# Building the first tile's convolution on TensorE and in PSUM in a fused conv + two-FFN kernel

**Trace summary.** The page is one execution under the profiler, slowest core; times in us unless marked ns, Lnnn a source line. Parts: engine busy times, 40 slices in busy tenths (PEclk is TensorE's granted clock), DMA queues, the critical chain, the costliest instruction groups (busy, mean ns, idle before and its releaser), DMA issues.

```text
span 2325.4 us, 48316 instructions
## 1 busy us (share of the span) xinstructions
PE 2279.8 (98%) x19460; PEld 1838.0 (79%) x19460; DVE 1760.8 (76%) x1862; ACT 1320.3 (57%) x1608; POOL 63.3 (3%) x55
## 2 busy tenths in 40 slices
PE   3999999999999999999999999999999999999998
PEld 3788888888888888888888888888888888888887
DVE  7777877777877778777778777787777777777865
ACT  3555555555655555555555556555555556565554
POOL 8200000000000000000000000000000000000000
PEclk9999999999999999999999999999999999999999
DMA  6100000000000000000000000000000000000000
GB/s 141 23 8 11 16 16 16 16 0 16 16 16 16 9 7 16 16 16 16 0 16 16 16 16 11 4 16 16 16 16 0 16 16 16 16 14 2 7 8 15
DMA packets 243242, 37.10 MB, mean 16 GB/s; under 512 B 237072, under 2 KB 241168, under 8 KB 243216
## 3 DMA queue, kind: packets, MB, share of 16 engines
q1 hardware_dynamic: 241104, 36.47, 8.9%
q10 hardware_dynamic: 2112, 0.26, 0.1%
HBM read 24.12 MB, written 12.58 MB: 16 GB/s over the span
## 4 chain that ended last, share of the span: by engine, by line
PE 97%; DVE 2%; ACT 0%; issue 0%; DMA 0%; SPq 0%; DVEq 0%
PE py L343 30%; PE ph L309 25%; PE ph L322 20%; PE py L354 20%; DVE conv L648 1%; PE py L345 1%; PE ph L311 0%; PE py L356 0%; DVE g_lo L612 0%; DVE g L603 0%; PE ph L324 0%; DMA x_squares<-in_x 0%; DVE a_rest L624 0%; ACT act L430 0%; DVE x_turn L636 0%
## 5 line engine op out<-in xcount | busy, mean ns | idle before, releaser
L430 ACT ACTIVATE act<-ph 128x1024 f32<-128x1024 f32 x512 | 521.0, 1018 | 639.5 <-PE ph L324 639.5
L612 DVE TENSOR_TENSOR g_lo<-g,g_hi 128x1024 fp32r<-128x1024 f32 x512 | 630.9, 1232 | 77.8 <-ACT g_hi L424 72.2
L343 PE MATMUL py<-g_hi,wout 64*128 64x512 f32 x2048 | 559.5, 393 | 0.4 <-DVE g_lo L612 0.4
L345 PE MATMUL py<-g_hi,wout 64*128 64x512 f32 x2048 | 559.5, 393 | 0.0
L605 DVE SCALAR_TENSOR_TENSOR g<-ph,act 128x1024 f32<-128x1024 f32 x256 | 312.7, 1221 | 233.4 <-ACT act L430 233.4
L343 PEld LDWEIGHTS py<-g_hi,wout 64*128 64x128 f32 x2048 | 379.1, 185 | 92.8 <-DVE g_lo L612 0.8
L603 DVE TENSOR_TENSOR g<-ph,act 128x1024 f32<-128x1024 f32 x256 | 312.4, 1220 | 182.1 <-ACT act L430 182.1
L424 ACT ACTIVATE g_hi<-g 128x1024 fp32r<-128x1024 f32 x256 | 271.3, 1060 | 281.0 <-DVE g L603 279.0
L345 PEld LDWEIGHTS py<-g_hi,wout 64*128 64x128 f32 x2048 | 379.1, 185 | 0.3
L309 PE MATMUL ph<-a_hi,win 64*128 64x512 f32 x1024 | 323.0, 395 | 33.1 <-DVE a_rest L624 23.1
L311 PE MATMUL ph<-a_hi,win 64*128 64x512 f32 x1024 | 323.0, 395 | 0.0
(11 more groups left out here) (78 smaller groups left out, 5366.4 us busy)
## 6 DMA issues: line engine op xcount, KB each, us to landing
x_squares<-in_x SPq DMA_DIRECT2D x252, 64.0 KB, 2.3
out_y<-raw_in SPq DMA_DIRECT2D x192, 64.0 KB, 1.8
raw_out<-in_moe_w_out SPq DMA_DIRECT2D x8, 384.0 KB, 4.7
raw_in<-in_moe_w_in SPq DMA_DIRECT2D x8, 256.0 KB, 3.5
raw_in<-in_moe_w_in SPq DMA_DIRECT2D x16, 128.0 KB, 4.0
x_squares<-in_x ACTq DMA_DIRECT2D x4, 64.0 KB, 2.8
taps_raw<-in_weight SPq DMA_DIRECT2D x1, 0.2 KB
```

The lines of the kernel that those rows point to most:

```text
L343: mm_0 = nc.tensor.matmul(py[:, 0], w[low, f, col:col + P], g_part[low, s, toks], start=first and i == 0, stop=final and i == 5)
L345: mm_1 = nc.tensor.matmul(py[:, 1], w[high, f, col:col + P], g_part[high, s, toks], start=first and i == 0, stop=final and i == 5)
L430: nc.scalar.activation(act[:, j % 2], src, ACT.Relu if layer else ACT.Tanh).then_inc(act_ready, 1)
L612: nc.vector.tensor_tensor(g_lo[:, j % G_BUFS], g[:, j % 2], g_hi[:, j % G_BUFS].bitcast(F32), ALU.subtract).then_inc(g_lo_ready, 1)
```

**Starting point.**

- median of 3 executions: 2326.25 us (2326.09 to 2330.57)
- profiled execution's own time: 2327.25 us
- its span in the trace: 2325.4 us
- TensorE (PE) busy: 2279.8 us, 98%
- VectorE (DVE) busy: 1760.8 us, 76%
- ScalarE (ACT) busy: 1320.3 us, 57%
- GpSimd (POOL) busy: 63.3 us, 3%
- PE's share of the chain that ended last: 97%

**Reference program.**

```python
# x: (4, 4096, 192), weight: (8, 7), w_in: (192, 2048), w_out: (2048, 192)
w = softmax(weight, axis=-1)
x_pad = concatenate([zeros((B, 6, D)), x], axis=1)
x = einsum('hk,bskhg->bshg', w, windows of 7 of x_pad).reshape(B * S, D)
h = x @ w_in_1;                g = h - tanh(h);   x = g @ w_out_1
h = maximum(x @ w_in_2, 0.0);  out = (h * h) @ w_out_2
```

**Patch.** It concerns the first two tiles; the loop over the others is as it was.

- GpSimd builds a 128x128 unit diagonal and multiplies it by each of the seven rest taps. TensorE convolves the first tile's rest channels with these seven float32 matrices, in PSUM (`py[:, 1]`), instead of VectorE.
- The main channels of the first tile, and of the second up to its last tap, add up in PSUM (`py[:, 0]` and `py[:, 2]`) instead of SBUF.
- TensorE's first two steps start when the main operands are split (`in_split` 1), and take the pieces of rest after.
- VectorE does the second tile's main taps ahead of its rest taps, five of them before the first `make_g`, and at most one in most steps; the two first `make_g` follow each other.
- The loads of the first rest channels are issued behind the exponential; main and rest loads have semaphores of their own; GpSimd holds the second layer's weights back until given steps are done.

```diff
+        first_main, first_rest_sum, second_main = py[:, 0], py[:, 1], py[:, 2]
+        square, taps_square = g[:, 1, taps * P:(taps + 1) * P], g[:, 1, 0:taps * P].rearrange("p (k c) -> p k c", k=taps)
...
         # gpsimd
+            nc.gpsimd.memset(square, 1.0).then_inc(square_ready, 1)
+            for done, sign in ((1, 1), (2, -1)):
+                pool.wait_ge(square_ready, done)
+                nc.gpsimd.affine_select(out=square, in_=square, compare_op=ALU.is_ge, fill=0.0, base=0,
+                                        pattern=[[sign, P]], channel_multiplier=-sign).then_inc(square_ready, 1)
+            pool.wait_ge(square_ready, 3)
+            pool.wait_ge(taps_ready, 1)
+            nc.gpsimd.tensor_tensor(taps_square, square.unsqueeze(1).to_broadcast([P, taps, P]),
+                                    taps_of[:, 1, :].unsqueeze(2).to_broadcast([P, taps, P]),
+                                    ALU.mult).then_inc(taps_square_ready, 1)
+            steps_made = {4: 4, 5: 7, 6: 10, 7: 12}
             for n in range(2 * quarters):
+                if n in steps_made:
+                    pool.wait_ge(g_ready, steps_made[n])
...
         # tensor
+            def first_of_hidden():
+                pe.wait_ge(weights_ready, 1)
+                pe.wait_ge(in_split, 1)
+                w, main, rest = win[0], pieces(0)[:3], pieces(0)[3:]
+                for j in range(2):
+                    for i, (part, moving) in enumerate(main):
+                        mm_0 = nc.tensor.matmul(ph[:, j, 0], w[low, part, columns(j, 0)], moving[low, :],
+                                                start=i == 0, stop=False)
...
+                pe.wait_ge(in_split, 2)
...
             pe.wait_ge(taps_ready, 1)
-            for two in range(0, steps, 2):
+            pe.wait_ge(taps_square_ready, 1)
+            pe.wait_ge(x_copied, 2)
+            pe.wait_ge(x_turned, 2)
+            for k in range(taps):
+                mm = nc.tensor.matmul(first_rest_sum, taps_square[:, k, :], x_turn[:, 1, k:k + TILE],
+                                      start=k == 0, stop=k == taps - 1)
+            mm.then_inc(first_rest, 1)
+            first_of_hidden()
+            for two in range(2, steps, 2):
...
         # scalar
-            for k in range(P // SQUARE):
-                load_square(sc, 0, 1, k, P + (k * SQUARE) % REST)
             sc.wait_ge(taps_step, 2)
             nc.scalar.activation(taps_exp[:], taps_soft[:], ACT.Exp,
                                  accum_out=taps_stat[:, 1:2]).then_inc(taps_step, 1)
+            for k in range(P // SQUARE):
+                load_square(sc, 0, 1, k, P + (k * SQUARE) % REST)
...
-            copy_x_main(0)
-
+            copy_x(0)
             first_weights(0)
-            copy_x_rest(0)
             first_weights(1)
             round_in_main(0)
             copy_x_main(1)
             round_in_rest(0)
-            for j in range(steps):
+            copy_x_rest(1)
+            for j in range(2):
+                nonlinear(0, j, j)
+            for j in range(2):
+                round_g(0, j, j)
+            for j in range(2, steps):
...
         # vector
             turn_x(0, 0)
             turn_x(0, 1)
-            conv_steps(0, range(N_CONV // 2 + 1))
-            low_main(0, conv, in_rounded, in_split, 0)
+            conv_steps(0, range(taps - 1))
+            low_main(0, first_main, in_rounded, in_split, 0)
             turn_x(1, 0)
-            conv_steps(0, range(N_CONV // 2 + 1, N_CONV))
-            low_rest(0, conv, in_rounded, in_split, 0)
+            conv_steps(1, range(2))
+            low_rest(0, first_rest_sum, in_rounded, in_split, 0)
             turn_x(1, 1)
-            conv_steps(1, range(1))
-            for j in range(steps):
+            conv_steps(1, range(2, 5))
+            for j in range(2):
+                make_g(0, j, j)
+            low_g(0, 0)
+            conv_steps(1, range(5, 6))
+            low_g(1, 1)
+            for j in range(2, steps):
                 if j == 7:
                     low_operands(0, conv, in_rounded, in_split, 1)
+                if j < 4:
+                    ve.wait_ge(g_lo_ready, j - 1)
                 make_g(0, j, j)
-                if 2 <= j < 7:
-                    conv_steps(1, range(2 * j - 2 - (j == 2), 2 * j))
+                if j < 7:
+                    conv_steps(1, range(j + 4, j + 5 + (j == 6)))
                 low_g(j, j)
```

More of the change, by code:

```diff
@@ L155, in conv_ffn_ffn @@
         weights_ready = sem("weights_ready")
-        x_loaded = sem("x_loaded")
+        x_loaded = [sem("x_main_loaded"), sem("x_rest_loaded")]
+        square_ready = sem("square_ready")
+        taps_square_ready = sem("taps_square_ready")
+        first_rest = sem("first_rest")
+        first_cross = sem("first_cross")
         x_turned = sem("x_turned")
@@ L182, in conv_ffn_ffn, with conv_before, copied_before, swap_of @@
         g_used = sem("g_used")
-        N_COPIED, N_CONV, N_X = 4, 2 * (taps - 1), 2 * (P // SQUARE) * DMA
+        N_COPIED, N_CONV, N_X = 4, 2 * (taps - 1), (P // SQUARE) * DMA
         N_Y = channels // SQUARE * DMA
         low, high = slice(0, REST), slice(REST, P)
+        first_main, first_rest_sum, second_main = py[:, 0], py[:, 1], py[:, 2]
+        square, taps_square = g[:, 1, taps * P:(taps + 1) * P], g[:, 1, 0:taps * P].rearrange("p (k c) -> p k c", k=taps)
+        assert (taps + 1) * P == PER_STEP * TILE
+        def conv_before(t):
+            return 0 if isinstance(t, int) and t == 0 else N_CONV * t - (taps - 1)
+        def copied_before(t):
+            return 0 if isinstance(t, int) and t == 0 else N_COPIED * t - 1
+        def swap_of(t):
+            return conv[:, 1] if isinstance(t, int) and t == 0 else mid_swap
         block = ctx.enter_context(nc.Block())
@@ L192, in load_square @@
             dst = x_squares[k * SQUARE:(k + 1) * SQUARE, part].rearrange("p (s d) -> p s d", d=SQUARE)
-            queue.dma_start(dst, rows).then_inc(x_loaded, DMA)
+            queue.dma_start(dst, rows).then_inc(x_loaded[part], DMA)
         @block.sync
@@ L327, in into_hidden_b @@
                 mm_0.then_inc(h_ready, 1)
+            def first_of_hidden():
[6 more added lines that the diff above has]
+                                                start=i == 0, stop=False)
+                        mm_1 = nc.tensor.matmul(ph[:, j, 1], w[high, part, columns(j, 1)], moving[high, :],
+                                                start=i == 0, stop=False)
+                    mm_0.then_inc(h_half, 1)
+                    mm_1.then_inc(h_half, 1)
+                for j in range(2):
+                    pe.wait_ge(h_half, 2 * j + 2)
+                    for part, moving in main:
+                        nc.tensor.matmul(ph[:, j, 1], w[low, part, columns(j, 1)], moving[low, :],
+                                         start=False, stop=False)
+                        nc.tensor.matmul(ph[:, j, 0], w[high, part, columns(j, 0)], moving[high, :],
+                                         start=False, stop=False)
+                pe.wait_ge(in_split, 2)
+                for j in range(2):
+                    part, moving = rest[0]
+                    mm_1 = nc.tensor.matmul(ph[:, j, 1], w[low, part, columns(j, 1)], moving[low, :],
+                                            start=False, stop=False)
+                    mm_0 = nc.tensor.matmul(ph[:, j, 0], w[high, part, columns(j, 0)], moving[high, :],
+                                            start=False, stop=False)
+                    mm_1.then_inc(first_cross, 1)
+                    mm_0.then_inc(first_cross, 1)
+                for j in range(2):
+                    pe.wait_ge(first_cross, 2 * j + 2)
+                    for i, (part, moving) in enumerate(rest):
+                        mm_0 = nc.tensor.matmul(ph[:, j, 0], w[low, part, columns(j, 0)], moving[low, :],
+                                                start=False, stop=i == 1)
+                        mm_1 = nc.tensor.matmul(ph[:, j, 1], w[high, part, columns(j, 1)], moving[high, :],
+                                                start=False, stop=i == 1)
+                    mm_0.then_inc(h_ready, 1)
+                    mm_1.then_inc(h_ready, 1)
@@ L351, in out_of_hidden @@
                     pe.wait_ge(out_summed, 2 * before)
+                if first_use and layer == 0 and j == 0:
+                    pe.wait_ge(conv_step, 2 * (taps - 1))
                 for i, (b, g_part) in enumerate(((0, g_hi), (1, g_hi), (0, g_lo), (1, g_lo))):
@@ L391, in _ @@
             pe.wait_ge(taps_ready, 1)
-            for two in range(0, steps, 2):
+            pe.wait_ge(taps_square_ready, 1)
[7 more added lines that the diff above has]
+            for two in range(2, steps, 2):
                 for k in (two, two + 1):
-                    split, tile = (in_split, 0) if k == 0 else (None, None)
-                    into_hidden_a(0, k, k, split, tile, first_use=True)
```

(82 more changed lines are left out.)

**Forecast.** The prediction took TensorE to bound the kernel almost from end to end (97% of the chain that ended last). From 2326 us it took 11 us for the earlier first step and 6 us behind it: 2309 us, range 2302 to 2317.

**After the run.** The kernel now needs 0.71% less time.

The changed kernel takes 2311.16 us (median of 6 executions, 2309.76 to 2311.86) against 2326.66 us before: 15.5 us less, a ratio of 0.9929 (95% interval 0.9917 to 0.9942; the ratio is worked out from all executions, the medians alone give 0.9933). Its profiled execution has a span of 2309.2 us, 16.2 us less.

A forecast was written before the change was run, and what follows sets the result against it.

The forecast's parts named there:

- TensorE's standing and slow time at the start: Whole kernel: TensorE bounds 97% of the chain; no matmul goes, only its standing still or slow running at the start can.
- The first step at 18 us: TensorE's first hidden-layer step: begins at 18 us instead of 29.27, a gain of 11 us.
- the delay by the moved loads: First tile's transposes: rest loads issued about 4 us later, so they end at 10 us instead of 8.0.
- Main taps at 0.7 to 1.2 us each: VectorE, first tile: six main taps at this price, a rounding and a subtraction, main ready at 15.5 to 19 us.
- 6 us behind the first step: TensorE after its first step: half of 10.0 us of waits for `g` and some slow stretches go, 6 us.
- The other side: First two tiles: GpSimd's diagonals and held-back weights stall and cool TensorE, about 20 us, 2332 us; chance of slower 0.03.

**Why the prediction was right, and where it was off.**

**What gained.** The gain is 15.5 us, ratio 0.9929 (0.9917 to 0.9942), and two parts carry it. With the first tile's rest channels put back on VectorE alone the kernel took 2319.71 us instead of 2311.16; with the main sums put back into SBUF alone, 2318.59 us; with both put back 2326.76 us, where the kernel before, timed beside it, took 2326.98. Both act on one chain, VectorE's queue ahead of TensorE's first steps: the first part takes six taps off it, the second lets the rest run unhindered by GpSimd. The parts that stayed in (main pieces first, the order of the taps, the holds on GpSimd, the moved loads) bring nothing in sum once these two are gone. Not all of the first part is TensorE's doing: put back on VectorE, the six rest taps took 8.11 us in SBUF, where six taps into PSUM take 4.67 us, so about 3.4 us of that chain are GpSimd's hindrance again. Rest taps on VectorE with their sum in PSUM were not tried, so what TensorE is worth over that stays open.

**That TensorE's standing and slow time at the start is all there is to win: right.** The first hidden step began at 19.69 instead of 29.27 us (9.6 us), later waits fell from 10.0 to 7.2 us (2.8 us), and hidden-layer work at the low clock from 15.3 to 8.2 us, half of which counts (3.5 us): 15.9 of the 16.2 us that the span lost.

**The first step at 18 us: 1.7 us early.** The prediction let the transposes end at 10 us and gave the seven float32 matmuls 6 to 12 us, less once the clock rises. The rest transpose ended at 10.80 us, since the rest loads, issued behind the exponential, were awaited for 3.81 us more, and the matmuls took 8.81 us. The prediction had these loads issued about 4 us later; it was 1.9 us (from 2.73 instead of 0.81 us). With the loads issued first again, the matmuls began at 8.34 us, the first step at 16.91, and the kernel took 2308.94 us (ratio 0.9922, 0.9909 to 0.9936, which overlaps the changed kernel's): the prediction had the delay by the moved loads, but as a given, not as a loss, of up to about 2 us, that this part of the change brings. Each float32 matmul stands in the trace as two records, 0.85 us apart at the low clock and 0.43 at the high. The split pieces' pairs, taken as one pass each, follow each other in 0.43 and 0.23 us. So a float32 matmul takes 1.70 us against 0.43 at the low clock, four passes' worth, and 0.86 against 0.23 at the high, a little under four. The Trainium skill, FP8 and Floating Point Precision, TensorE Precision Notes, says that a true float32 matmul makes four passes through the array; this trace agrees, with 1.70 us against 0.43.

**Main taps at 0.7 to 1.2 us each: right in range, the reason not seen.** The prediction divided 8.56 us by seven taps and read 1.22 us as the price of a tap. It was an average over taps of very different length: in the kernel before, that row's own seven had a median of 0.77 us and one of 2.71 (shortest/median/longest in ns):

```profile
L648 DVE SCALAR_TENSOR_TENSOR conv<-x_turn,taps_of,conv x7: 750/767/2710, 8.2 to 15.0; 128x512 f32<-128x512 f32 x7
```

In PSUM, beside GpSimd at work, none of the first tile's taps took over 0.76 us. With the sums in SBUF and GpSimd at work single taps took up to 2.80 us and the subtraction behind them 2.74; with the sums in SBUF and GpSimd held idle, no tap was over 0.753 us and the subtraction took 0.69. So PSUM is no faster in itself: it keeps VectorE clear of GpSimd. The Trainium skill, SBUF — State Buffer, SBUF: two separate sides, says that a VectorE operation with two SBUF inputs and a GpSimd operation that reads SBUF exclude each other for a whole instruction; the stretched taps agree (2.80 us beside a GpSimd instruction of 2.34), and so does their absence with one input in PSUM (0.756 at most). The prediction gave no reason for the lower end of its range, yet 7.4 of the 15.5 us hang on the sums in PSUM: with them back in SBUF the first step began at 23.10 us instead of 19.69, 1.0 us of it by loads that landed later. That the taps came out at the lower end was luck as far as the prediction goes.

**6 us behind the first step: 6.3 us.** The prediction took 5 us of waits, half of 10.0, and 1 us of slow stretches; it was 2.8 us of waits and 3.5 us of clock. The sum came right by luck. That the float32 convolution warms TensorE up shows: the hidden-layer matmuls behind it took 0.39 us, where the first ones took 0.62 us before, and 0.62 again with the rest channels back on VectorE. It did not last: after a wait of 1.9 us the clock stood at 0.51 from 26.3 to 29.8 us.

**The other side, GpSimd late by the diagonals and the holds (2332 us): did not come.** The forecast allowed about 20 us for it, which on 2309 us would make 2329; the 2332 us are not worked out. No wait of TensorE in the changed kernel's trace names GpSimd or a load of weights. Without the holds the kernel took 2309.64 us (ratio 0.9926, 0.9913 to 0.9940), which cannot be told apart from 2311.16.

**Open.** Main pieces first and the new order of the taps were not tried alone. In the changed trace the rest operand was split at 21.6 us while TensorE had begun at 19.69, so the first can be worth up to 1.9 us; together with the loads' loss of about 2 us that would fit a sum of nothing, but this is argued, not shown. And more seems to be left: ahead of the 4.1 us for which TensorE still waits for the second tile's rest operand, the changed kernel's VectorE has a subtraction of 3.40 us beside GpSimd, whose like takes 1.23 us when GpSimd is idle:

```profile
53.45 2.70 POOL L309 TENSOR_TENSOR win<-raw_in,win 128x1024 fp32r<-128x1024 f32 x1
...
53.84 3.40 DVE L705 TENSOR_TENSOR g_lo<-g,g_hi 128x1024 fp32r<-128x1024 f32 x1
...
61.51 1.23 DVE L705 TENSOR_TENSOR g_lo<-g,g_hi 128x1024 fp32r<-128x1024 f32 x1 [1.19 <-ACT g_hi L504]
```

An estimate from these rows is that 2.2 of the 4.1 us are GpSimd's hindrance; no run tried it.

**What to carry to other kernels.**

A mean over a group that runs beside GpSimd can hide a few long instructions among short ones: look at the median and the longest before calling it a price, and put one operand of a VectorE chain into PSUM where GpSimd works at the same time. An idle TensorE can take a convolution as float32 matmuls with diagonals, even at four passes each (8.81 us for seven), if that takes a chain off the engine that releases its first step. Undo the parts of a change one by one and together: here the sum (8.5 + 7.4 us) against the whole (15.6 us) showed that the rest of it gained nothing in sum.

**What the runs showed of the hardware.**

ScalarE's four loads of 64 KB, issued from 2.73 instead of 0.81 us and so beside the first weight loads on SyncE's queue (from 3.25 us), were not waited out until 10.09 us; issued first, both transposes were done by about 8.2 us. The second transpose started between 9.55 and 11.06 us in the traces of six kernels that issue these loads alike, so the start of TensorE's convolution shifts by more than a microsecond without any edit to it.

VectorE and GpSimd slowed each other, not only VectorE: GpSimd's cast of 128x512 took 1.07 us beside VectorE's sums in SBUF, and 0.61 us beside the same sums in PSUM.
